# Order of VectorE's last weight split and its first two output scalings in the mixture-of-experts stage

## The edit

In VectorE's work for slot 1, the scalings of slots 0 and 1 are issued ahead of part 3 of the low split of slot 2's weights, not behind it. For all other slots the order stays as it was (scaling, then part 3), and the branch is gone. No instruction is added or removed, and no wait is changed.

```diff
                 if more:
                     split_lo(dve, nc.vector, t + 1, 2, buf, lo_dve)
                 if static(t) and t == 1:
+                    scale(0, 0)
+                scale(t, p)
+                if more:
                     split_lo(dve, nc.vector, t + 1, 3, buf, lo_dve)
-                    scale(0, 0)
-                    scale(t, p)
-                else:
-                    scale(t, p)
-                    if more:
-                        split_lo(dve, nc.vector, t + 1, 3, buf, lo_dve)
```

## The program it belongs to

```python
def _moe2_ref(x, w_gate, w_output_gate, w1, w2):   # x 2304 x 512, 8 experts, w1[e] 512 x 1024, w2[e] 1024 x 512
    logits = x @ w_gate
    e_idx = np.argmax(logits, axis=1)
    probs = softmax(logits)
    gate_w = probs[np.arange(N), e_idx]
    eom = 1.0 / (1.0 + np.exp(-(x @ w_output_gate)))
    for e in range(E):
        mask = e_idx == e
        h = np.maximum(x[mask] @ w1[e], 0.0)
        ye = h @ w2[e]
        out[mask] = gate_w[mask, None] * eom[mask, e, None] * ye
    return out.astype(np.float32)
```

## Baseline

| | before |
|---|---|
| median of 3 runs | 1036.93 us (1036.73 to 1037.33) |
| the profiled execution: its time, its span | 1037.33 us, 1035.5 us |
| TensorE matmuls busy | 1004.8 us, 97% of the span |
| VectorE busy | 617.7 us, 60% |
| ScalarE busy | 590.7 us, 57% |
| GpSimd busy | 414.1 us, 40% |
| granted TensorE clock | 0.997 |

### Profiler output for the unedited kernel

One profiled execution on the slowest core, in us unless ns is written; L12 is line 12 of the kernel. 1 busy time (PEld: TensorE's weight loads), 2 busy tenths in 40 slices (PEclk: granted clock), 3 DMA queues, 4 the chain that ended last, 5 costly groups with the idle time before them and its releaser, 6 DMA issues.

```text
span 1035.5 us, 19649 instructions
## 1 busy us (share of the span) xinstructions
PE 1004.8 (97%) x6923; PEld 835.6 (81%) x6923; DVE 617.7 (60%) x1204; ACT 590.7 (57%) x922; POOL 414.1 (40%) x725
## 2 busy tenths in 40 slices
PE   7999999999998999999999999999999999999996
PEld 5877877877876788888888888889978888888884
DVE  5778787877876433422322242234788777777773
ACT  4777777777776332322322232223548888888883
POOL 4777777777776000000000000000007666666763
PEclk9999999999999999999999999999999999999998
DMA  4222232332210310021002001103579256451110
GB/s 114 76 63 63 75 70 53 72 84 53 70 40 22 93 51 21 1 52 31 1 21 55 7 1 42 40 1 83 183 269 396 105 203 240 153 194 41 33 41 34
DMA packets 85387, 84.07 MB, mean 81 GB/s; under 512 B 49711, under 2 KB 64559, under 8 KB 85298
## 3 DMA queue, kind: packets, MB, share of 16 engines
q1 hardware_dynamic: 81778, 72.41, 23.7%
q0 software_dynamic: 3520, 10.49, 3.0%
HBM read 69.24 MB, written 15.21 MB: 82 GB/s over the span
## 4 chain that ended last, share of the span: by engine, by line
PE 65%; DVE 1%; SPq 0%; issue 0%; DMA 0%; ACT 0%; POOL 0%; ACTq 0%; POOLq 0%
PE y_ps L1163 19%; PE h_ps L1146 19%; PE y_ps L1227 15%; PE row_ps L1227 7%; PE h_ps L1258 2%; PE row_ps L1132 2%; PE y_ps L1217 1%; DMA y_rows<-r_buf 0%; SPq L965 0%; SPq L961 0%; PE h_ps L1132 0%; POOL out_dram L1054 0%; DVE y_row L1697 0%; DVE g_lo L1484 0%; DVE g_buf L1479 0%
## 5 line engine op out<-in xcount | busy, mean ns | idle before, releaser
L1479 DVE TENSOR_TENSOR g_buf<-r_buf 128x512 f32<-128x512 f32 (+1 forms) x80 | 51.1, 639 | 222.0 <-ACT r_buf L1331 221.3
L1331 ACT ACTIVATE r_buf<-h_ps 128x512 f32<-128x512 f32 (+1 forms) x80 | 44.4, 555 | 235.3 <-PE h_ps L1146 231.8
L947 POOL TENSOR_TENSOR w_lo<-w_experts,w_hi 128x2048 fp32r<-128x2048 f32 x20 | 125.1, 6255 | 78.3 <-ACT w_hi L1390 78.2
L1390 ACT ACTIVATE w_hi<-w_experts 128x2048 fp32r (+1 forms) x100 | 150.4, 1564 | 0.5 <-PE row_ps L1227 0.5
L1065 POOL MEMSET ones<- 128x128 bf16 x1 | 0.2, 209 | 357.9 <-DVE x_lo L1465 357.9
L947 DVE TENSOR_TENSOR w_lo<-w_experts,w_hi 128x1024 fp32r<-128x1024 f32 (+1 forms) x80 | 136.9, 1753 | 4.5 <-ACT w_hi L1390 4.2
L476 ACT ACTIVATE e_sb<-s_sb,stats,live 128x576 f32<-128x576 f32 x144 | 124.5, 866 | 20.9 <-POOL stats L262 19.6
L1146 PE MATMUL h_ps<-x_hi,w_in_hi 128*128 128x512 f32 (+1 forms) x320 | 119.9, 375 | 2.3 <-DVE x_lo L1465 2.3
L1163 PE MATMUL y_ps<-g_hi,w_out_hi 128*128 128x512 f32 (+1 forms) x320 | 118.0, 369 | 1.6 <-DVE g_lo L1484 1.6
L1146 PE MATMUL h_ps<-x_hi,w_in_lo 128*128 128x512 f32 (+1 forms) x320 | 117.9, 369 | 0.0
L1146 PE MATMUL h_ps<-x_lo,w_in_hi 128*128 128x512 f32 (+1 forms) x320 | 117.8, 368 | 0.0
(11 more groups left out here) (250 smaller groups left out, 2226.1 us busy)
## 6 DMA issues: line engine op xcount, KB each, us to landing
w_experts<-in_moe_w_dram SPq DMA_DIRECT2D x18, 2048.0 KB, 9.6
y_rows<-y_row SPq DMA_DIRECT2D x36, 128.0 KB, 2.5
k_raw<-in_k_dram SPq DMA_DIRECT2D x32, 128.0 KB, 3.1
q_raw<-in_q_dram SPq DMA_DIRECT2D x32, 128.0 KB, 3.0
w_raw<-in_moe_w_in_dram SPq DMA_DIRECT2D x16, 256.0 KB, 3.1
v_nat<-in_v_dram SPq DMA_DIRECT2D x16, 256.0 KB, 2.7
y_T<-in_moe_w_out_dram SPq DMA_DIRECT2D x16, 256.0 KB, 2.8
y_early<-y_row SPq DMA_DIRECT2D x32, 128.0 KB, 2.4
```

Of the source, the lines that this page charges most:

```text
L947: alu.tensor_tensor(group_of(w_lo, g)[:, c0:c1], raw_group(buf, g)[:, c0:c1], group_of(w_hi, g)[:, c0:c1].bitcast(F32), ALU.subtract).then ...
L1390: nc.scalar.activation(group_of(w_hi, g)[:, c0:c1], raw_group(buf, g)[:, c0:c1], ACT.Copy).then_inc(hi_done, 1)
L1479: V.tensor_tensor(g_buf[:, 0:cols], r_buf[:, 0:cols], r_buf[:, 0:cols], ALU.mult).then_inc(sq_done, 1)
```

## Timing with the edit

New time over old: 1.0053, so slower.

The changed kernel is slower: 1042.57 us median of 6 runs (1040.16 to 1043.45) against 1036.66 us before, now also over 6 runs (1036.33 to 1037.33). The ratio is 1.0053, 95% interval 1.0040 to 1.0065, that is 4.1 to 6.7 us. The profiled execution took 1041.85 us, its span is 1040.1 us.

The account below looks back on a forecast made before the run. The prediction took TensorE to bound the kernel where the change acts; its terms summed to 0 - 0 = 0 on the path, perhaps 0.1 us either way, giving 1036.9 us, range 1036.3 to 1037.6.

Parts of the forecast that it names:

- TensorE bounds the stage, and only a later start of some matmul costs time: Last expert stage, 760 to 860 us: TensorE fully busy at clock 1.00, so reordering VectorE costs only if some matmul starts later.
- The scalings can run at once when moved up: VectorE, slots 0 and 1: both banks are already complete, so the scalings start at about 781.2 and 781.8 us.
- The moved subtraction keeps its 2.29 us: VectorE's w_lo subtraction runs from 782.5 to 784.8 us, 1.3 us later, 1.0 us before its first reader at 785.83.
- Nothing moves on GpSimd's side: Scaled rows come 2.2 us sooner, but GpSimd stores the first only at 788.09, after its 6.05 us split; no store or gather moves.
- The strongest way to be slower: Moved w_lo subtraction beside GpSimd's split stretches by 2.29 us; h_T_lo and output matmuls slip about 2.2 us, to 1039.1; slower 0.02.

## Review

### Why the prediction was wrong

**The main cause.** VectorE's moved subtraction (w_lo from w_experts and w_hi, both in SBUF) now starts behind GpSimd's subtraction of the same kind (GpSimd's split) and does not run until that one has finished. It took 6.13 us instead of 2.29, TensorE stopped for 3.40 us waiting for h_T_lo, the VectorE operation behind it, and after the stop TensorE ran part of the time at half its clock. The kernel went from 1036.66 to 1042.57 us.

**What the prediction held.** It said that VectorE's reordering is free: the inputs of the two scalings that now go first are complete, the moved part ends at 784.8 us, 1.0 us ahead of its first reader, and h_T_lo behind it waits for ScalarE in any case. It gave 1036.9 us and 96% to a time within 0.2% of before.

- *TensorE bounds the stage, and only a later start of some matmul costs time.* Right: TensorE was busy 20.00 of 20 us in the stage before and 16.60 after, and that is where the loss is.
- *The scalings can run at once when moved up.* Right: they ran back to back, 0.66 us apart, with no wait.
- *The moved subtraction keeps its 2.29 us.* This is the step that failed. The duration was carried over from a place where VectorE started 0.71 us ahead of GpSimd's split (781.17 against 781.88) to one where it starts 0.62 us behind it. The order of the two starts decides. With GpSimd's split held back until VectorE's part was done, and all else as changed, the part took 2.28 us (the kernel still took 1039.53 us, through two new waits for the late split and the gather behind it). With half of GpSimd's split left out it took 3.94 us: 2.20 us off GpSimd's operation, 2.19 off VectorE's, and the kernel took 1038.34 us. With only one of the two scalings moved, VectorE started 0.05 us ahead, took 2.28 us, and the kernel took 1036.90 us, as before. With a copy of 0.17 us added there, VectorE started 0.04 us behind, took 6.70 us, and the kernel took 1042.09 us.
- *Nothing moves on GpSimd's side.* Wrong, and it follows from the same step: GpSimd's split was 1.45 us shorter (4.60 against 6.05), since it no longer waited for VectorE, and the first store came 1.45 us sooner in the stage (21.46 us behind the first gather against 22.91). No matmul came sooner by it.
- *The strongest way to be slower, +2.2 us by a part that stretches by one more 2.29 us, 2%.* The place and the direction were right, and the size and the chance were not. The part stretched by 3.84 us, which is what was left of GpSimd's operation when VectorE's was issued (785.63 - 781.65 = 3.98 us), less 0.1. And no price was put on TensorE's clock after a stop.

**How the 5.9 us add up.** The stop costs 3.60 us in the profiled execution, the matmuls after it take 1.58 us longer, 5.2 us in all. With TensorE given 14 unneeded matmuls (3.19 us) inside the stop, the granted clock stayed at 1.00 and the kernel took 1039.74 us, 3.1 us over its kernel before, although its useful matmuls began as late. From the stage's first gather to the end of the span, the profiled executions took 270.3 us before, 275.8 and 275.6 us for the changed kernel, and 273.6 us with the unneeded matmuls. So about 3.1 to 3.6 us are the wait itself. By the traces the clock costs 1.6 to 2.1 us; by the medians it would be up to 2.8. The medians are the less certain: the changed kernel's own runs spread over 3.3 us (1040.16 to 1043.45) where the kernel before spreads over 1.0, and of 23 more executions of the kernel before 22 lay from 1035.94 to 1037.26 us and one at 1039.26. That the length and moment of the clock's fall vary from run to run would explain the wider spread. The fastest of the six runs had a mean granted clock of 0.997 and the slowest 0.993, but the four between them (0.994 to 0.996) are in no such order, so this is argued and not shown.

**It could have been read beforehand.** The kernel before shows the exclusion in each slot, from the other side. Timeline of VectorE and GpSimd, one slot of its loop:

```profile
806.31 2.28 DVE L947 TENSOR_TENSOR w_lo<-w_experts,w_hi 128x2048 fp32r<-128x2048 f32 x1
...
806.74 6.32 POOL L947 TENSOR_TENSOR w_lo<-w_experts,w_hi 128x2048 fp32r<-128x2048 f32 x1 [3.47 <-ACT w_hi L1390]
```

GpSimd's ends 4.47 us after VectorE's (813.06 - 808.59). At the place of the change it was also 4.47 us (787.93 - 783.46), though GpSimd had started 0.28 us later relative to VectorE there and took 0.27 us less. An operation whose length shrinks by as much as its start is late, with its end pinned to another engine's end, looks like one that waits inside its own record, and the runs above confirm it here. So 4.5 us was GpSimd's real work, 1.6 us of its 6.05 was waiting, and the prices of both orders could be estimated from the trace: 1.6 us on GpSimd, off the path, or up to about 4.5 us on VectorE, on it.

The runs settle that it is start order and exclusion; which resource the two operations exclude each other from, no run here shows. The Trainium skill, SBUF — State Buffer, section "Who interferes with whom", names the mechanism: the second SBUF input of a VectorE instruction comes through a read interface shared with GpSimd, so that instruction contends with a GpSimd one that reads SBUF; "Issue order, not op shape, decides who blocks." On the order every run here agrees (2.28 us when first, even by 0.05 us, and 6.70 us when second by 0.04). By the same section a VectorE instruction with at most one SBUF input, outside its two-port modes, does not contend; here GpSimd's split took 4.60 us while a scaling out of PSUM (780.99, 0.74 us as in the kernel before) ran beside its start, which agrees. The Trainium skill, TensorE: Matmul & The Clock Gate, section "What's actually happening", has the clock at either 1.2 or 2.4 GHz depending on how busy TensorE has been; in the changed kernel's trace the granted clock read 0.50 from 790 to 792 us, behind the stop, and 1.00 from 794 us on, which agrees.

### What to carry to other kernels

Before moving a VectorE operation with two SBUF inputs, look at what GpSimd runs around its old and its new place, and at which of the two starts first: the duration in the trace holds only for that order. Where two overlapping operations on these engines end a fixed distance apart, however their starts lie, suspect that they exclude each other, and let the more urgent one start first; here VectorE's lead was 0.71 us and the change delayed it by 1.3 us. And a stop of TensorE of some 3.4 us cost 1.6 us or more on top in this kernel, because the clock fell with it.

### What the runs showed of the hardware that was not expected

- The wait for the other engine is inside the recorded duration: VectorE's 6.13 and 6.70 us are 3.98 and 4.56 us of waiting for GpSimd's end (785.63 and 785.28) and 2.15 and 2.14 us of work. The view of waits shows TensorE waiting for h_T_lo (3.4 us) and its weight loads for VectorE's w_lo (3.6 us), and no wait of VectorE for GpSimd.
- A difference of 0.1 us in start order (VectorE 0.05 us ahead with one scaling moved, 0.04 us behind with a copy of 0.17 us added) changed the kernel by about 5.5 us.
- GpSimd's split, held back by a semaphore until VectorE's part was done, started 1.09 us after that part had ended.
- Where the granted clock fell differed. In both profiled executions of the changed kernel, with a stop of 3.4 us, it fell only after the matmuls had begun again: in the second of them it was 1.00 from 786 to 790 us, then 0.60 and 0.55 in the next two windows of 2 us. In the kernel with the small copy, with a stop of 4.10 us, it fell within the stop: 0.96 from 786 to 788 us, without a matmul, and 0.50 from 788 on. Shorter stops, one of 1.3 us with half of the split left out, and two of 1.33 and 1.72 us with the split held back, left it at 1.00.
